# Padding in front of the operands of the matrix products, and three ReLU products ahead of the output products

### What is the reference?

```python
# layer 1: x -> x
gate = sigmoid(causal conv of 5 taps over the rows of x)      # moe_conv_w
x = (gate * (x @ w_val)) @ w_out                              # 512 -> 512 -> 512
# layer 2: x -> result
h = np.maximum(x @ w_in, 0.0)                                 # 512 -> 1024
gate = sigmoid(conv of 3 taps, one row to each side, over the rows of h)
return (h * gate @ w_out).astype(np.float32)                  # 1024 -> 512
```

### What was edited?

Two tensors of padding (192 and 160 bytes of each partition) are put in, one ahead of the large tensors and one behind h. hid(2) is moved ahead of out(0); with it chunk 1's slices move to hghB and hglB, chunk 2's to hghA and hglA, chunk 2's gh and gl to gh_last and gl_last over the memory of xT, and the waits and the orders of ScalarE and VectorE follow. The output banks of chunks 1 and 2 change places.

```diff
+        over_x = ExitStack()
+        gh_last, gl_last = sb("gh_last", [P, CT, N], f32r, over_x), sb("gl_last", [P, CT, N], f32r, over_x)
+        over_x.close()
         xT = sb("xT", [P, CT, B, XROW])
...
         nval = sb("nval", [P, 2])
+        sb("to_256_bytes", [P, 48])
         over_W = ExitStack()
...
         h = sb("h", [P, FT, B * HROW + 1])
+        sb("h_to_256_bytes", [P, 40])
         gh, gl = sb("gh", [P, CT, N], f32r), sb("gl", [P, CT, N], f32r)
 
-        hgh, hgl, hg = (hghA, hghA, hghB), (hglA, hglA, hglB), (hgA, hgA, hgB)
+        hgh, hgl, hg = (hghA, hghB, hghA), (hglA, hglB, hglA), (hgA, hgB, hgA)
+        ghs, gls = (gh, gh, gh_last), (gl, gl, gl_last)
...
-        OB = lambda c, m: ps[:, (0 if c == CHUNKS - 1 else 4) + m, :]
+        OB = lambda c, m: ps[:, (0 if c == 1 else 4) + m, :]
...
                         elif k == 0 and c == 1:
+                            pe.wait_ge(relu_done, FT * CHUNKS - 3 + m)
+                        elif k == 0:
                             pe.wait_ge(o_free, m + 1)
-                        elif k == 0:
-                            pe.wait_ge(relu_done, FT * CHUNKS - 3 + m)
...
             hid(1)
+            hid(2)
             pe.wait_ge(w2l_done, FT)
             out(0, range(CT))
-            hid(2)
             out(1, range(CT))
...
             def split_g(c, j):
-                if j == 0 and c > 0:
-                    act.wait_ge(h_mm, FT * c)
+                if j == 0 and c == 1:
+                    act.wait_ge(h_mm, FT)
...
                 elif gg == 0 and c == 1:
+                    act.wait_ge(h_mm, FT * CHUNKS)
+                elif gg == 0:
                     act.wait_ge(o_mm, CT)
-                elif gg == 0:
-                    act.wait_ge(h_mm, FT * CHUNKS)
...
             gates2(0, 0)
+            split_g(2, 0)
+            split_g(2, 1)
             relu(1, 2)
             high2(0, 0)
             first_tap2(0, 2)
...
             gates2(0, 3)
-            split_g(2, 0)
-            split_g(2, 1)
             high2(0, 3)
 
-            act.wait_ge(xl_later, CT * 2)
-            for m in range(CT):
-                copy_out(0, m)
-            relu(2, 0)
+            for gg in range(4):
+                relu(2, gg)
             first_tap2(1, 0)
...
+            high2(1, 3)
+
+            act.wait_ge(xl_later, CT * 2)
             first_tap2(2, 0)
-            high2(1, 2)
-            gates2(1, 3)
+            copy_out(0, 0)
+            copy_out(0, 1)
             first_tap2(2, 1)
+            copy_out(0, 2)
+            copy_out(0, 3)
             gates2(2, 0)
...
             gated2(0, 0)
+            gated1_low(2, 0)
+            gated1_low(2, 1)
             low2(0, 0)
...
-            gated1_low(2, 0)
-            gated1_low(2, 1)
             low2(0, 3)
...
+            for c in (1, 2):
+                taps2(c, 0)
+                taps2(c, 1)
+                gated2(c, 0)
+                taps2(c, 2)
+                low2(c, 0)
+                gated2(c, 1)
+                taps2(c, 3)
+                low2(c, 1)
+                gated2(c, 2)
+                gated2(c, 3)
+                low2(c, 2)
+                low2(c, 3)
```

More of the change, by code:

```diff
@@ L584, in part @@
                         cols = slice(m * P, (m + 1) * P)
-                        last = product(HB(m), Wh[:, k, cols], Wl[:, k, cols], gh[:, k, :], gl[:, k, :], k == 0, k == CT - 1)
+                        last = product(HB(m), Wh[:, k, cols], Wl[:, k, cols], ghs[c][:, k, :], gls[c][:, k, :], k == 0, k == CT - 1)
                     if ks[-1] == CT - 1:
@@ L706, in split_g @@
             def split_g(c, j):
-                if j == 0 and c > 0:
-                    act.wait_ge(h_mm, FT * c)
+                if j == 0 and c == 1:
+                    act.wait_ge(h_mm, FT)
                 act.wait_ge(g_mul, CT * c + 2 * j + 2)
-                act.activation(gh[:, 2 * j:2 * j + 2, :], g[:, 2 * j:2 * j + 2, :], ACT.Copy).then_inc(gh_done, 1)
+                act.activation(ghs[c][:, 2 * j:2 * j + 2, :], g[:, 2 * j:2 * j + 2, :], ACT.Copy).then_inc(gh_done, 1)
             with act.If(banded(act)):
@@ L828, in _ @@
             gates2(0, 3)
-            split_g(2, 0)
-            split_g(2, 1)
             high2(0, 3)
-            act.wait_ge(xl_later, CT * 2)
-            for m in range(CT):
-                copy_out(0, m)
-            relu(2, 0)
+            for gg in range(4):
+                relu(2, gg)
             first_tap2(1, 0)
-            relu(2, 1)
             first_tap2(1, 1)
             gates2(1, 0)
-            relu(2, 2)
-            high2(1, 0)
             first_tap2(1, 2)
             gates2(1, 1)
-            relu(2, 3)
-            high2(1, 1)
+            high2(1, 0)
             first_tap2(1, 3)
             gates2(1, 2)
+            high2(1, 1)
+            gates2(1, 3)
+            high2(1, 2)
+            high2(1, 3)
+            act.wait_ge(xl_later, CT * 2)
             first_tap2(2, 0)
-            high2(1, 2)
-            gates2(1, 3)
+            copy_out(0, 0)
+            copy_out(0, 1)
             first_tap2(2, 1)
+            copy_out(0, 2)
+            copy_out(0, 3)
             gates2(2, 0)
-            high2(1, 3)
             first_tap2(2, 2)
@@ L1000, in gated1_low @@
                 two = slice(2 * j, 2 * j + 2)
-                dve.tensor_tensor(gl[:, two, :], g[:, two, :], gh[:, two, :].bitcast(f32), ALU.subtract).then_inc(gl_done, 1)
+                dve.tensor_tensor(gls[c][:, two, :], g[:, two, :], ghs[c][:, two, :].bitcast(f32), ALU.subtract).then_inc(gl_done, 1)
             with dve.If(banded(dve)):
@@ L1124, in _ @@
             gated2(0, 0)
[L1125 to L1132, removed]
             gated1_low(2, 0)
             gated1_low(2, 1)
-            low2(0, 3)
[L1136 to L1159, removed]
+            low2(0, 0)
+            for gg in (2, 3):
+                taps2(0, gg)
+                gated2(0, gg - 1)
+                low2(0, gg - 1)
+            gated2(0, 3)
+            low2(0, 3)
+            for c in (1, 2):
[11 more added lines that the diff above has]
+                low2(c, 3)
 def kernel(**inputs):
```

### What does the profiler show before the change?

One profiled execution on the slowest core, in us unless ns is written; L12 is line 12 of the kernel. 1 busy time (PEld: TensorE's weight loads), 2 busy tenths in 40 slices (PEclk: granted clock), 3 DMA queues, 4 the chain that ended last, 5 costly groups with the idle time before them and its releaser, 6 DMA issues.

```text
span 280.3 us, 4450 instructions
## 1 busy us (share of the span) xinstructions
PE 268.7 (96%) x1552; PEld 207.3 (74%) x1552; DVE 187.3 (67%) x452; ACT 158.8 (57%) x362; POOL 41.0 (15%) x67
## 2 busy tenths in 40 slices
PE   2999999999999999999999999999999999997995
PEld 1444458888788888888888888888888888776884
DVE  0794367788899992698960896688603578999200
ACT  1132659889999991754543506675334466874410
POOL 1081016867233220000000000000000000000000
PEclk9999999999999999999999999999999999999999
DMA  6999715545672000000000000000021000000321
GB/s 206 368 346 301 284 37 150 154 127 182 189 223 75 4 0 2 5 0 2 0 0 0 2 0 0 0 2 1 0 103 49 0 0 0 1 2 0 150 78 72
DMA packets 11864, 21.83 MB, mean 78 GB/s; under 512 B 1728, under 2 KB 1728, under 8 KB 11712
## 3 DMA queue, kind: packets, MB, share of 16 engines
q1 hardware_dynamic: 11408, 21.50, 23.8%
q10 hardware_dynamic: 432, 0.02, 0.1%
HBM read 18.37 MB, written 3.15 MB: 77 GB/s over the span
## 4 chain that ended last, share of the span: by engine, by line
PE 79%; DVE 12%; ACT 5%; DMA 1%; issue 1%; SPq 0%
PE ps L516 16%; PE ps L518 16%; PE ps L517 16%; PE ps L416 11%; PE ps L487 6%; PE ps L447 6%; PE ps L465 6%; DVE hgB L1082 4%; ACT prob L652 3%; DVE hgA L1082 2%; PE ps L473 2%; DVE hglA L1095 2%; DMA win<-in_win 1%; DVE hgA L1089 1%; DVE hgB L1089 1%
## 5 line engine op out<-in xcount | busy, mean ns | idle before, releaser
L652 ACT ACTIVATE prob<-prob,low 128x256 f32<-128x256 f32 (+1 forms) x96 | 46.0, 486 | 4.4 <-DVE low L902 4.4
L518 PE MATMUL ps<-gh,Wl 128*128 128x512 f32 x96 | 38.3, 399 | 0.0
L517 PE MATMUL ps<-gl,Wh 128*128 128x512 f32 x96 | 37.9, 394 | 0.0
L516 PE MATMUL ps<-gh,Wh 128*128 128x512 f32 x96 | 37.7, 392 | 0.0
L766 ACT ACTIVATE h<-ps 128x512 f32<-128x512 f32 x24 | 14.4, 598 | 39.8 <-PE ps L518 39.6
L416 PE MATMUL ps<-win,w1t 128*128 128x512 f32 x64 | 31.0, 646 | 5.2 <-DMA win<-in_win 5.2
L1082 DVE SCALAR_TENSOR_TENSOR hgA<-h,cw,hgA 128x512 f32<-128x512 f32 x32 | 21.9, 746 | 20.1 <-ACT hgA L778 20.1
L927 DVE SCALAR_TENSOR_TENSOR g<-xT,cw,g 128x512 f32<-128x512 f32 x48 | 32.8, 746 | 2.2 <-ACT g L691 2.2
L902 DVE CUSTOM_DVE_ANT_0 prob<-ps,bias 128x256 f32<-128x256 f32 x80 | 30.0, 413 | 2.6 <-PE ps L447 2.6
L416 PEld LDWEIGHTS ps<-win,w1t 128*128 128x128 f32 x64 | 13.1, 207 | 21.6 <-issue 16.2
L516 PE MATMUL ps<-hghA,w2h 128*128 128x512 f32 x64 | 25.2, 393 | 0.7 <-DVE hglA L1095 0.7
(11 more groups left out here) (87 smaller groups left out, 502.4 us busy)
## 6 DMA issues: line engine op xcount, KB each, us to landing
q_rows<-in_q SPq DMA_DIRECT2D x12, 256.0 KB, 4.6
kW<-in_k SPq DMA_DIRECT2D x12, 256.0 KB, 4.6
v_own<-in_v SPq DMA_DIRECT2D x12, 256.0 KB, 3.1
out<-xT SPq DMA_DIRECT2D x5, 512.0 KB, 2.8
w<-in_w SPq DMA_DIRECT2D x8, 256.0 KB, 11.7
v_win<-in_v SPq DMA_DIRECT2D x10, 192.0 KB, 3.1
w1t<-in_w1t SPq DMA_DIRECT2D x4, 256.0 KB, 4.4
win<-in_win SPq DMA_DIRECT2D x4, 256.0 KB, 5.2
```

The costliest lines, as they stand in the source:

```text
L516: pe.matmul(out, w_hi, x_hi, start=first, stop=False)
L517: pe.matmul(out, w_hi, x_lo, start=False, stop=False)
L518: return pe.matmul(out, w_lo, x_hi, start=False, stop=final)
L652: act.activation(part, part, ACT.Exp, scale=-1.0, bias=low[:, t % 2, i:i + 1], accum_out=total[:, t % 2, i:i + 1]).then_inc(exp_done, 1)
```

### How long did it take before?

| | before |
|---|---|
| median of 3 runs | 281.39 us |
| the profiled execution, its own time | 282.07 us |
| its span | 280.3 us |
| TensorE matmul busy (share of the span) | 268.7 us (96%) |
| VectorE busy | 187.3 us (67%) |
| ScalarE busy | 158.8 us (57%) |
| granted TensorE clock in all 40 slices of the span | full |
| 96 matmuls each of `ps<-gh,Wh`, `ps<-gl,Wh`, `ps<-gh,Wl`, mean | 392, 394, 399 ns |
| ReLU out of PSUM, 24 of them, mean | 598 ns |
| tap of VectorE in layer 2 (L1082), mean | 746 ns |

### What happened to the run time?

Run time went down by 0.58%.

The changed kernel takes 280.31 us (median of 20 runs, 278.12 to 281.26), the kernel before 281.39 us (20 runs, 280.61 to 282.16): ratio 0.9942, 95% interval 0.992 to 0.9964, so it is faster by about half a per cent. The median hides two levels. Eight runs have a mean granted TensorE clock of 1.000 and lie at 278.12 to 278.61 us (median 278.45), twelve have 0.994 and lie at 280.30 to 281.26 us (median 280.67). Both levels count in the ratio, which goes by all runs (their means are 279.78 and 281.41 us) and so isn't the quotient of the two medians. The profiled run is one with the full clock: 278.61 us, span 276.8 us.

What follows compares the result with a forecast made beforehand. Behind the attention TensorE was taken to set the time, through the pace of one product and few stalls: 281.4 - 1.9 (pace) - 3.1 + 1.9 (stalls) = 278.3 us, range 273.8 to 280.4 us.

Steps and rivals of the forecast that it cites:

- The pace of the ReLU products: Three ReLU products behind the attention: padding brings them to the output products' pace, 288 x 0.0067 = 1.9 us less.
- The old stalls: Output products, waiting on slices of chunks 1 and 2: the new order removes these stalls, 3.1 us less.
- The new stall: Third ReLU product, fifth part: waits for a bank that relu(2,0) empties behind chunk 0's last high2, 1.9 us more.
- The clock: TensorE behind the attention: products were counted at full clock, with no term for a lower one.
- The slow side: Padding changes nothing for TensorE and ScalarE holds the third ReLU product by 4 us or more: 282.5 us; slower 0.08.
- The fast side: Every product gains another 0.0067 us from the offset, 720 x 0.0067 = 4.8 us, part given back by the slices' chain.

### Why was the prediction right in its direction and missed the clock?

**What set the outcome.** Between the two profiles the change removes 1.3 us of slow reading and 3.1 us of stalls, and adds a stall of 2.0 us: 2.5 us less behind the attention. In 12 of 20 executions TensorE's mean granted clock is 0.994 instead of 1.000, and these executions are 2.2 us longer (280.67 against 278.45 us, medians). That is why the median moves by 1.1 us only, from 281.39 to 280.31 us (ratio 0.9942, 0.992 to 0.9964). With the first ReLU step of chunk 2 moved ahead of chunk 0's last sigmoid and high part, so that the stall went, the kernel took 276.74 us (ratio 0.9838, 0.9796 to 0.988) and no run of four showed a lower clock. The main cause of the small gain is that stall with the clock behind it.

**The pace of the ReLU products: right, but for gh_last.** The forecast was that padding brings all three from 0.2334 to 0.2267 us a matmul, since only gh and gl lay at another offset: 1.9 us. The paddings alone in the old order gave that: each ReLU product went from 22.41 to 21.76 us, and the kernel to 279.33 us, ratio 0.9929. In the changed kernel ReLU products 0 and 1 gain the same 0.65 us each, but the third stays at 0.233 us. The step that failed is the sentence that gh_last, at the start of memory, would be as good. It starts at a multiple of 64 and of 128 bytes but not of 256. Moved on by 128 bytes, it was read at 0.227 us. So 1.3 us came, not 1.9.

**The old stalls: right.** 3.1 us were to go once chunks 1 and 2 make their slices under the output product before theirs. Output products 1 and 2 went from 23.07 and 23.59 to 21.76 us each, 3.14 us less, and the new order without padding gave the same 3.14 us.

**The new stall: right in place and size.** It was forecast at 1.9 us, ahead of the fifth part of the third ReLU product, behind the first ReLU step of chunk 2 at the end of chunk 0's chain. The gap there is 2.20 us between starts where 0.23 is usual, 2.0 us more, and that ReLU step begins on ScalarE at 196.32 us, as chunk 0's last copy to the high part (from 195.36 us, 1.06 us) ends.

**The clock: missed.** The sum took the full clock for granted, as in the table of the profile before. It held in 8 of 20 executions. Their median, 278.45 us, is what the sum of 278.3 us describes, and that the two are so close is partly luck: they are 2.9 us below the kernel before, of which 2.5 us are traced above and not the 3.1 us of the sum. The other 0.4 us lie within the scatter of the weight product at the start, by which alone the two profiles differ by 1.0 us. It is luck too that the median of all runs, 280.31 us, lies inside the range, 0.1 us below its upper end; nothing in the range was worked out for a lower clock.

In the other twelve executions the mean clock was 0.994. None of them was profiled; one of the kernel with gh_last moved by 128 bytes was. Behind its gap of 2.50 us the granted clock went to 0.50, the lower of its two levels, 1.2 of 2.4 GHz, and matmuls started 0.427 us apart, 1.6 us lost over nine. "TensorE: Matmul & The Clock Gate" of the Trainium skill says under "What's actually happening" that the array's clock passes either half or all of its pulses and follows how busy the array has been. The same page of the Trainium skill says under "Wait — 56ns, not 53.3ns?" that back-to-back matmuls at the lower level start exactly N over 1.2 GHz apart. The trace agrees with both, 0.427 us for 512 columns right behind the gap. That gap and clock belong together is shown by taking the gap away: none of 4 runs and, with denser work still, none of 5 dipped, against 12 of 20 and 8 of 10 with it.

How often a gap brings the clock down isn't settled:

| kernel | gap | padded | runs at the lower clock |
|---|---|---|---|
| the new order without padding | 2.07 us | no | 0 of 10 |
| the change | 2.20 us | yes | 12 of 20 |
| the change, gh_last 128 bytes on | 2.50 us | yes | 8 of 10 |
| the new order without padding, one ScalarE copy more ahead of the stall | 3.01 us | no | 2 of 10 |
| the change, stall taken away | none | yes | 0 of 4 |
| the change, stall taken away and gh_last 128 bytes on | none | yes | 0 of 5 |

Were it the length of the gap alone, the fourth row would be the worst of the table; it has 2 of 10, though on another chip than rows 1, 3 and 5. "TensorE: Matmul & The Clock Gate" of the Trainium skill says, under "What's actually happening", that the chip judges activity by its own count of time, which doesn't start with the kernel, so that the place where the clock changes varies from run to run. The split among equal executions fits that, and so does the start of the kernel, where the pace of TensorE doubled at 11.3 us in one profile and at 9.4 us in the other; that the dips hang on it is not shown. Also open is the rest of the 2.2 us between the levels, of which the half clock itself gives 1.6. Part of it may lie at the start: in the one profiled execution with a dip the pace doubled at 10.5 us, and the product of weights took 30.6 us against 30.0 in the profile of the change.

**The slow side that was named** was a stall of 4 us or more and 282.5 us. It did not come; the stall had its size, and what lengthened the time was the clock behind it. **The fast side**, another 0.0067 us on every product, did not come either: outside their stalls the output products went from 0.2272 to 0.2267 us a matmul.

### What carries over to other kernels?

Where one kind of matmul runs at a slower steady pace than others of its shape, look at where its moving operand starts: 352 bytes of padding took 0.0067 us off each of 288 of them and 1.7 us off the kernel, and every buffer the reads are moved to needs the same care. When work is reordered, ask which stall it makes in the middle of dense work, not only which it removes: the two microseconds of idle TensorE cost up to four in the executions in which the clock fell, and moving one ReLU step ahead of a sigmoid and a copy brought the kernel from 0.9942 to 0.9838 of before. Look at the single times and clocks of equal runs: a median can sit on the worse of two levels.

### What was not expected of the hardware?

- A tensor read as the moving operand from an offset of 128 bytes beyond a multiple of 256, with the weights at a multiple, was paced at 0.233 us, and from a multiple at 0.2267. With the weights at 64 beyond a multiple, the same gh_last ran at 0.229 us, an operand at 160 beyond at 0.2334, and an operand at 64 beyond at 0.2267 to 0.2276. So it isn't the moving operand's offset alone; what the rule between the two is stays open.
- The half clock came right behind a gap of 2.50 us and lasted for 3.6 us, in a core that was dense before and behind it.
- The product of weights at the start took 29.7 to 31.0 us in eight traces, whatever the kernel, and was the longer the later its pace doubled (8.6 us in the shortest, 11.3 us in the longest). Differences of a microsecond between two single profiles ahead of the changed stage say nothing of the change.
- A mean clock below 1.000 isn't by itself lost time. Of 21 runs of the kernel before, 14 had 0.998 or 0.999 and took 280.50 to 281.19 us, and the seven with 1.000 took 281.64 to 282.99 us. None of the 14 was profiled, so where their clock was low is not shown.
- "TensorE: Matmul & The Clock Gate" of the Trainium skill gives, under "Wait — 56ns, not 53.3ns?", 215.7 ns from start to start for 512 columns at 2.4 GHz; the example that opens the page has bf16 operands. The best steady pace here was 226.7 ns with split fp32r operands, and no run here shows where the 11 ns go.
